# A fused attention, mixture-of-experts and feed-forward kernel: G's first columns by repeated products, five chunks of the row softmax earlier, all half-experts before the first turn, four w1 pieces ahead of the loads

## The chip, the cores and the metric

One core of a Trainium2 chip runs the whole program. The metric is the device time in microseconds (us) of one execution; lower is better. TensorE (PE) does the matmuls and the transposes, VectorE (DVE), ScalarE (ACT) and GpSimd (POOL) the rest, and SyncE (SP) issues all DMAs into one queue that 16 DMA engines serve.

## What is computed

```python
# attention: a linear recurrence over t, per batch and head (B=4, H=8, S=768, D=48)
cur = einsum('bhd,bhe->bhde', u * kt, vt); y[t] = einsum('bhd,bhde->bhe', rt, state + cur)
state = w * state + einsum('bhd,bhe->bhde', kt, vt)
# soft mixture of experts: N=3072 tokens, DM=384, E=8 experts of 4 slots, F1=1024
logits = x @ phi                                   # 3072 x 32
d = softmax over tokens;  slot_input = d.T @ x     # 32 x 384
slot_out[e] = relu(slot_input[e] @ w1[e]) @ w2[e]
c = softmax over slots (rows);  x2 = c @ slot_out
# feed-forward: F2=2048
h = x2 @ w_in;  g = elu(h);  out = g @ w_out
```

All data are float32. Since x2 = c @ slot_out has rank 32, the kernel never forms x2: it computes G = slot_out @ w_in (32 x 2048) and then h = c @ G.

## The kernel before

**Attention.** 24 units (6 chunks of 128 time steps, 4 batches each), `attend_chunk` on each engine, an order written out by hand with semaphores. SP's `load_chunk` (L364) loads for every unit one of 24 w1 pieces (`load_w1`, 512 KB), then r and k of the same batch in the next chunk (`load_r`, `load_k`, 192 KB each in runs of 192 bytes) and v of the batch before (`load_v`). In the last chunk the remaining four w1 pieces are loaded at once. GpSimd's `k_to_nat(un + 2)` scales k (k_nat), PE's `turn_k` turns it, GpSimd's `products` makes r*u*k, VectorE's `bonus_of` sums it, ScalarE's `diagonals` writes it into scores.

**Experts.** `slot_in` accumulates the slot inputs while the last exponentials are made. Then slot_T is ready and PE does `expert_in(g, n)`: group g of four experts, half n of the 1024 hidden columns, four experts side by side in the four 32-column groups of the array. Hidden values go through relu (ScalarE half 0, VectorE half 1), `expert_turn(g)` turns them, and hidden_T is copied out of PSUM by the same two engines. `turn_weights` turns the row-softmax weights into c_T, in the same PSUM banks 5 and 6 that `expert_turn(0)` uses. VectorE makes these weights in one go over all six chunks after slot_T (L1089 to L1110: maximum, shift, [exp on ScalarE], sum, epsilon, reciprocal, product, row_hi, two row_parts) and only then takes its half of hidden. The parts are float32r: c_T holds for each token four groups of 32 rows, high, high, low, low (row_parts[:, :, 0:2] is the high part, 2:4 the rest), so that one product with a G_T whose four groups are high, low, high, low gives the full precision.

**Change-over.** `expert_out` and `expert_out_turn` give slot_out_T. Four dummy products (L810) stand before the last turn. G is four products side by side for each c, one group of 512 columns in each 32-row group of bank 3 (L816 to L822). VectorE splits it into high and low (G_parts); columns 0 to 511 are spread over the four groups with a product with a 0/1 matrix (`spread_G`) and copied to G_T; the other 1536 columns are moved by 12 small DMAs (L440, G_moved[1..3]).

**Feed-forward.** For each of 6 chunks of 512 tokens (Fori over 1 to 4) and each of 16 blocks f of 128 columns: `ffn_in(i, f + 4)` (one 512-column product), exp and neg_part on ScalarE, elu, elu_hi, elu_lo on VectorE, then 12 products of 384 columns into four accumulators in banks 0 to 3 (hi*w_out_hi, hi*w_out_lo, lo*w_out_hi). Block 0 of chunk 0 is done in quarters of 128 tokens (`ffn_in_first`, `first_out_high`, `first_out_low`). During chunk 0 ScalarE makes w_out_hi and GpSimd w_out_lo, block by block.

## Time and profile before

| | |
|---|---|
| three timed runs | 404.45 us median (403.52 to 405.0) |
| profiled execution | 403.9 us, span 402.4 us |
| PE, DVE, ACT, POOL busy | 389.5, 267.5, 220.4, 103.6 us |
| PE busy in 20 to 40 us | 19.35 of 20 us |
| PE busy in 40 to 110 us | all 70 us; DMA share 0.97 to 1.03 |
| PE busy in 144 to 146 us | 0.86 of 2 us |
| PE busy in 180 to 182 us | 1.22 of 2 us |
| row maximum, row shift (six chunks) | 0.94, 0.96 us |
| split of G, first 128 columns | at 167.97 and 168.29, 0.29 us each |
| exp_h, neg_part of 128x512 | 0.60, 0.63 us |
| elu, elu_lo of 128x512 alone | 0.69, 0.69 us |
| the last turn of slot_out | from 164.33 us |
| landing of v, median | 5.5 us |
| DMA share in 15.5 to 17.5 us | 0.15 |

How to read the rows further down: a line of the timeline is start, duration, engine, line of the kernel, operation, what it writes and reads, its form, how many of them are merged, and in brackets the idle time before it and what ended that. A line of the chain is start, duration, what. PEclk is the share of full speed (2.4 GHz) that the clock had. PE's durations overlap, since matmuls are pipelined. A float32 product is two instructions on PE, a float32r product is one. A DMA's landing is counted from its issue.

### The profile page before, as it was taken

How to read it: one execution, taken by the hardware profiler on the slowest of the kernel's cores; microseconds unless marked ns; L12 is line 12 of the kernel's file. 1: busy time of each engine (PE TensorE's matmuls, PEld its weight loads, DVE VectorE, ACT ScalarE, POOL GpSimd, SP SyncE). 2: the span in 40 equal slices, each digit the busy share in tenths (PEclk: the TensorE clock that was granted, in tenths of full speed). 3: DMA queues.
4: the chain of work that ended last, by engine and by line, in shares of the span. 5: the costliest groups of instructions: out<-in, count | busy, mean ns of one | idle time of the engine just before them, and what ended most of it. 6: DMA issues, size and time to landing. Idle time of an engine off the chain costs nothing.

```text
span 402.4 us, 9718 instructions
## 1 busy us (share of the span) xinstructions
PE 389.5 (97%) x3584; PEld 345.7 (86%) x3584; DVE 267.5 (66%) x510; ACT 220.4 (55%) x505; POOL 103.6 (26%) x129
## 2 busy tenths in 40 slices
PE   7899999999999989998999999999999999999996
PEld 6788888888876444578999999999999999999996
DVE  5667777777764650189987767767767767767771
ACT  2687767676775123195655455554654464455441
POOL 5686767677850000144410000000000000000000
PEclk9699999999999999998999999999999999999999
DMA  7899999999999989930002000200200020002002
GB/s 127 175 256 233 234 230 218 225 235 231 218 319 383 411 329 375 382 95 0 2 0 81 0 2 0 78 0 0 78 0 0 0 78 0 0 0 80 0 2 80
DMA packets 87109, 51.87 MB, mean 129 GB/s; under 512 B 76960, under 2 KB 82208, under 8 KB 85664
## 3 DMA queue, kind: packets, MB, share of 16 engines
q1 hardware_dynamic: 87072, 51.38, 44.8%
q8 instruction: 24, 0.39, 0.4%
q14 instruction: 13, 0.11, 0.1%
HBM read 45.86 MB, written 4.72 MB: 126 GB/s over the span
## 4 chain that ended last, share of the span: by engine, by line
PE 86%; DVE 5%; ACT 3%; issue 3%; DMA 1%; POOL 1%; SPq 0%; DVEq 0%; ACTq 0%; POOLq 0%
PE psum L916 16%; PE psum L917 16%; PE psum L918 16%; PE psum L582 5%; PE psum L827 5%; PE psum L614 5%; PE psum L551 4%; PE psum L622 3%; PE psum L594 3%; PE psum L767 3%; PE psum L605 2%; PE psum L629 2%; ACT scores L1212 1%; DMA u_row<-in_u_dram 1%; PE psum L651 1%
## 5 line engine op out<-in xcount | busy, mean ns | idle before, releaser
L916 PE MATMUL psum<-w_out_hi,elu_hi 128*128 128x384 f32 x372 | 125.3, 337 | 1.4 <-DVE elu_lo L1168 1.4
L917 PE MATMUL psum<-w_out_lo,elu_hi 128*128 128x384 f32 x372 | 125.6, 338 | 0.0
L918 PE MATMUL psum<-w_out_hi,elu_lo 128*128 128x384 f32 x372 | 125.0, 336 | 0.0
L1334 ACT ACTIVATE exp_h<-psum 128x512 f32<-128x512 f32 x95 | 57.1, 601 | 98.6 <-PE psum L827 98.6
L1180 DVE SCALAR_TENSOR_TENSOR elu<-psum,neg_part 128x512 f32<-128x512 f32 x95 | 65.6, 691 | 57.6 <-ACT neg_part L1321 57.6
L917 PEld LDWEIGHTS psum<-w_out_lo,elu_hi 128*128 128x128 f32 x372 | 70.2, 189 | 3.7
L916 PEld LDWEIGHTS psum<-w_out_hi,elu_hi 128*128 128x128 f32 x372 | 70.3, 189 | 1.7 <-DVE elu_lo L1168 1.7
L1168 DVE TENSOR_TENSOR elu_lo<-elu,elu_hi 128x512 fp32r<-128x512 f32 x95 | 70.3, 740 | 0.1
L918 PEld LDWEIGHTS psum<-w_out_hi,elu_lo 128*128 128x128 f32 x372 | 70.3, 189 | 0.0
L1212 ACT ACTIVATE scores<-ident,bonus 128x128 f32<-128x128 f32 x192 | 58.7, 390 | 3.4 <-DVE bonus L959 3.3
L1321 ACT ACTIVATE neg_part<-exp_h 128x512 f32<-128x512 f32 x95 | 59.3, 625 | 0.1
L972 DVE COPY_PREDICATED scores<-mask,psum 128x512 f32<-128x512 uint32 x48 | 35.3, 740 | 27.3 <-ACT scores L1212 25.4
L1193 DVE CAST elu_hi<-elu 128x512 fp32r<-128x512 f32 x95 | 41.5, 437 | 0.1
L827 PE MATMUL psum<-c_T,G_T 128*128 (+1 forms) x95 | 37.1, 393 | 0.1
L532 POOL TENSOR_TENSOR w_out_lo<-w_out_raw,w_out_hi 128x384 fp32r<-128x384 f32 x16 | 17.4, 1107 | 58.9 <-ACT w_out_hi L1303 58.9
L582 PE MATMUL psum<-r_pair,k_pair 48*128 48x128 f32 x384 | 28.8, 291 | 1.1 <-DVE r_pair L966 0.9
L486 POOL TENSOR_TENSOR k_nat<-k_raw,k_table 128x384 f32<-128x384 f32 x23 | 23.0, 1002 | 22.2 <-PE psum L605 21.0
L614 PE MATMUL psum<-scores,v_sb 128*64 128x128 f32 x384 | 27.1, 285 | 0.0
L582 PEld LDWEIGHTS psum<-r_pair,k_pair 48*128 48x128 f32 x384 | 24.1, 193 | 3.3 <-DVE r_pair L966 2.1
L614 PEld LDWEIGHTS psum<-scores,v_sb 128*64 128x64 f32 x384 | 21.2, 140 | 4.2 <-issue 3.5
L1206 ACT COPY k_pair<-psum 128x512 f32<-128x512 f32 x23 | 13.4, 583 | 18.4 <-PE psum L551 18.4
L494 POOL TENSOR_TENSOR k_raw<-k_raw,u_row 128x384 f32<-128x384 f32 x22 | 22.2, 1007 | 3.2
(168 smaller groups left out, 418.8 us busy)
## 6 DMA issues: line engine op xcount, KB each, us to landing
w_sb<-in_moe_w_dram SPq DMA_DIRECT2D x24, 512.0 KB, 5.0
w<-in_moe_w_dram SPq DMA_DIRECT2D x8, 1536.0 KB, 9.0
r_raw<-in_r_dram SPq DMA_DIRECT2D x24, 192.0 KB, 4.8
k_raw<-in_k_dram SPq DMA_DIRECT2D x24, 192.0 KB, 4.8
v_sb<-in_v_dram SPq DMA_DIRECT2D x24, 192.0 KB, 5.5
out_dram<-out_sb SPq DMA_DIRECT2D x24, 192.0 KB, 1.9
w_in_sb<-in_moe_w_in_dram SPq DMA_DIRECT2D x3, 1024.0 KB, 12.5
w_out_raw<-in_moe_w_out_dram SPq DMA_DIRECT2D x4, 768.0 KB, 11.7
```

The lines of the kernel that those rows point to most:

```text
L582: m = pe.matmul(ps_A[two][:, a, :], k_pair[rows, i, a, :], r_pair[rows, i, a, :], start=True, stop=True)
L614: m = pe.matmul(ps_y[e0:e0 + HP, two, (a // 2) * P:(a // 2) * P + P], v_sb[:, b, h, :], scores[:, i, h, :], start=(first and a < 2), stop= ...
L827: pe.matmul(banks[4 + f % RING][:, :], G_T[:, f * P:(f + 1) * P], c_T[:, bass.ds(i * BANK, BANK)], start=True, stop=True).then_inc(ffn_don ...
L916: pe.matmul(acc, hi, w_out_hi[:, f, :], start=(f == 0), stop=False)
L917: pe.matmul(acc, hi, w_out_lo[:, f, :], start=False, stop=False)
L918: m = pe.matmul(acc, lo, w_out_hi[:, f, :], start=False, stop=(f == KF2 - 1))
L1168: dve.tensor_tensor(elu_lo[:, f % RING, :], elu[:, f % 2, :], elu_hi[:, f % RING, :].bitcast(F32), ALU.subtract).then_inc(lo_done, 1)
L1180: dve.scalar_tensor_tensor(out=elu[:, f % 2, :], in0=banks[4 + f % RING][:, :], scalar=0.0, in1=neg_part[:, f % 2, :], op0=ALU.max, op1=AL ...
L1193: dve.tensor_copy(elu_hi[:, f % RING, :], elu[:, f % 2, :]).then_inc(hi_done, 1)
L1212: m = act.activation(scores[:, i, h, :], ident[:, :], ACT.Copy, scale=bonus[:, i, h:h + 1])
L1321: act.activation(neg_part[:, f % 2, :], exp_h[:, f % 2, :], ACT.Relu, bias=1.0, scale=-1.0).then_inc(neg_ready, 1)
L1334: act.activation(exp_h[:, f % 2, :], banks[4 + f % RING][:, :], ACT.Exp).then_inc(exp_done, 1)
```

## The change

1. At the head SP loads w1 pieces 0 to 3 first, then in each unit piece un + 4; in the last chunk none.
2. The row softmax is made in two parts: chunks 0 to 4 (maximum and shift after y_done of all units, exp on ScalarE before exp_T, sum to reciprocal after fold_w, weights after slot_T) and then chunk 5; row_hi and row_parts as before over all.
3. `expert_in(1, 1)` comes before `expert_turn(0)`.
4. Three dummy products instead of four; those around the spread are gone.
5. w_in is loaded as columns 0 to 511 and columns 512 to 2047 instead of by c. G's columns 0 to 127 and 128 to 511 are computed four times, once in each group of partitions (`G_first`), so VectorE makes high and (in groups 1 and 3, by the column low_rows of -1 and 0) low in place. The other 1536 columns (`G_others`) are computed between ffn_in(0, 0) and ffn_in(0, 2), and split after block 0's elu_lo.
6. Block 0 of chunk 0 is done as a whole; block 0's fourth accumulator waits for G_parts; in chunk 0 elu_lo of a block follows its elu_hi at once. On ScalarE w_out_high(f) stands between the blocks' exp and neg.
7. Some tiles lie elsewhere (exp_h, elu, elu_hi, elu_lo), and semaphores are renamed.

```diff
@@ SP
+                    if first and b == 0:
+                        for n in range(B):
+                            load_w1(n)
                     if not last:
-                        load_w1(un)
-                    elif b == 0:
-                        for n in range(un, E * KD):
-                            load_w1(n)
+                        load_w1(un + B)
...
-            for c in range(KD):
-                sp.dma_start(w_in_sb[:, c, :], w_in_dram[:, c, :]).then_inc(w_in_loaded[c], 16)
+            for n, cols in enumerate((slice(0, BANK), slice(BANK, F2))):
+                sp.dma_start(w_in_sb[:, :, cols], w_in_dram[:, :, cols]).then_inc(w_in_loaded[n], 16)
...
-            sp.wait_ge(G_parts_ready, 4)
+            sp.wait_ge(G_parts_ready, 2)
@@ PE
             expert_in(1, 0)
+            expert_in(1, 1)
             expert_turn(0)
-            expert_in(1, 1)
...
-            for _ in range(4):
+            for _ in range(3):
                 pe.matmul(banks[6][:, 0:P], ones[:, :], ones[:, :], start=True, stop=True)
...
+            def G_first(bank, cols, c):
+                for j in range(GROUPS):
+                    m = pe.matmul(bank[j * GW:(j + 1) * GW, cols], slot_out_T[:, c], w_in_sb[:, c, cols],
+                                  start=(c == 0), stop=(c == KD - 1), skip_group_check=True)
+                return m
+
+            def G_others(c):
+                for n in range(1, F2 // BANK):
+                    m = pe.matmul(banks[3][(n - 1) * GW:n * GW, :], slot_out_T[:, c],
+                                  w_in_sb[:, c, n * BANK:(n + 1) * BANK],
+                                  start=(c == 0), stop=(c == KD - 1), skip_group_check=True)
+                return m
...
+            for c in range(KD):
+                m = G_first(banks[3], slice(0, P), c)
+            m.then_inc(G_first_done, 1)
+            G_first(banks[2], slice(P, BANK), 0)
             pe.wait_ge(cT_ready, UNITS // 4)
             pe.wait_ge(G_first_ready, 1)
+            ffn_in(0, 0)
+            G_first(banks[2], slice(P, BANK), 1)
+            G_first(banks[2], slice(P, BANK), 2).then_inc(G_first_done, 1)
+            pe.wait_ge(w_in_loaded[1], 16)
+            G_others(0)
+            G_others(1)
+            pe.wait_ge(G_first_ready, 2)
+            ffn_in(0, 1)
+            G_others(2).then_inc(G_done, 1)
+            for f in range(2, RING):
+                ffn_in(0, f)
...
+                    if first and f < RING:
+                        if f == 2:
+                            pe.wait_ge(G_moved[1], 16 * GROUPS)
+                            ffn_in(0, RING)
+                        elif f == 3:
+                            for n in range(RING + 1, 2 * RING):
+                                ffn_in(0, n)
...
+                            if f == 0 and b == B - 1:
+                                pe.wait_ge(G_parts_ready, 2)
@@ DVE
             attention(attend_chunk)
+            dve.wait_ge(y_done, UNITS)
+            row_shifts(EARLY, EARLY_CHUNKS)
             logits_T_to_sbuf(CHUNKS - 1)
...
             dve.tensor_tensor(fold_w[:, 1, :], fold_w[:, 1, :], fold[:, :], ALU.mult).then_inc(dve_step, 1)
+            row_inverses(EARLY)
...
+            row_weights(EARLY)
+            row_shifts(LATE, CHUNKS)
+            row_inverses(LATE)
+            row_weights(LATE)
...
+            for n, (bank, cols) in enumerate(((banks[3], slice(0, P)), (banks[2], slice(P, BANK)))):
+                dve.wait_ge(G_first_done, n + 1)
+                dve.tensor_copy(G_high[:, cols], bank[:, cols]).then_inc(G_high_ready, 1)
+                dve.wait_ge(G_high_ready, n + 1)
+                dve.wait_ge(low_rows_set, 3)
+                dve.scalar_tensor_tensor(out=G_T[:, cols], in0=G_high[:, cols].bitcast(F32), scalar=low_rows[:, :],
+                                         in1=bank[:, cols], op0=ALU.mult, op1=ALU.add).then_inc(G_first_ready, 1)
...
+                    if first and f < KF2 - 1:
+                        elu_lo_of(0, f, f)
+                    if first and f == 0:
+                        G_others_to_sbuf()
@@ ACT
+            act.wait_ge(rows_shifted, 1)
+            act.activation(row_w[:, 0:EARLY_CHUNKS * B, :], row_w[:, 0:EARLY_CHUNKS * B, :], ACT.Exp).then_inc(rows_exp, 1)
             act.wait_ge(top_ready, 2)
...
+            for f in range(RING):
+                exp_of(0, f, f < 2)
+                neg_of(f, f)
+                if f == 0:
+                    w_out_high(0)
+                if f < RING - 1:
+                    w_out_high(f + 1)
             chunks(act, ffn_group)
```

## Rows read from the trace of the kernel before

**Rows 1.** Chain that ended last, 186 to 400 us, shares by line
```profile
by line: PE psum L917 30.2%; PE psum L916 30.1%; PE psum L918 30.0%; PE psum L827 9.5%; ACT out_sb L1327 0.2%; issue 0.0%
```

**Rows 2.** Chain that ended last, in order of time, before expert_turn(0)
```profile
142.61 1.76 DVE row_parts L1108
144.40 0.70 DVE hidden L1117
145.14 1.16 PE psum L757 x8
```

**Rows 3.** Timeline of PE, expert_in and turn_weights: start, duration, engine, line, operation
```profile
136.00 7.93 PE L748 MATMUL psum<-w_sb,slot_T 128*32 128x512 f32 x72 [0.50 <-DVE slot_T L1083]
...
146.24 2.78 PE L748 MATMUL psum<-w_sb,slot_T 128*32 128x512 f32 x24
148.95 0.89 PE L782 MATMUL psum<-ident_r,row_parts 128*128 128x128 f32 x8
```

**Rows 4.** Timeline of DVE, 126 to 129 us
```profile
128.28 0.29 DVE L984 COPY logits_T<-psum 128x128 f32<-128x128 f32 x1 [2.27 <-PE psum L629]
```

**Rows 5.** Timeline, 163 to 168 us, dummy products, slot_out, G
```profile
163.33 1.16 PE L811 MATMUL psum<-ones 128*128 128x128 f32 x8
163.47 0.48 ACT L1298 COPY slot_out<-psum 128x384 f32<-128x384 f32 x1 [5.29 <-PE psum L767]
...
165.12 2.78 PE L819 MATMUL psum<-w_in_sb,slot_out_T 128*32 128x512 f32 x24 [0.30 <-DVE slot_out_T L1123]
```

**Rows 6.** Timeline of PE, first products of blocks 3 and 4, ffn_in(0, 9)
```profile
182.85 0.44 PE L916 MATMUL psum<-w_out_hi,elu_hi 128*128 128x384 f32 x1 [1.35 <-DVE elu_lo L1168]
...
186.84 0.34 PE L916 MATMUL psum<-w_out_hi,elu_hi 128*128 128x384 f32 x1
...
188.95 0.39 PE L827 MATMUL psum<-c_T,G_T 128*128 128x512 f32 x1
```

**Rows 7.** Timeline of PE, products of 32 columns by 128 and 386
```profile
127.12 1.08 PE L629 MATMUL psum<-y_T,phi_sb 128*32 128x128 f32 x32
...
131.20 2.16 PE L651 MATMUL psum<-x_sb,col_w 128*32 128x386 f32 x24
```

**Rows 8.** Timeline of DVE, an elu_hi beside GpSimd's w_out_lo
```profile
180.16 1.23 DVE L1193 CAST elu_hi<-elu 128x512 fp32r<-128x512 f32 x1
```

**Rows 9.** Issues by line, the moves to G_T from 173.5 us: issue to landing
```profile
DMA to landing us min/median/max: 2.0/2.0/2.0
```

**Rows 10.** The same: k issued at 17.7, w1 at 112.5 and 114.1/114.5, v at 115.1
```profile
DMA to landing us min/median/max: 4.3/4.3/4.3
...
DMA to landing us min/median/max: 5.1/5.1/5.1
...
DMA to landing us min/median/max: 6.2/6.7/7.3
...
DMA to landing us min/median/max: 8.0/8.0/8.0
```

**Rows 11.** Stretches: PE, PEld, DVE, ACT, POOL busy (instructions), PEclk, DMA share, GB/s
```profile
9.40:12.80 3.40, 1.15 (x9) 0.91 (x8) 3.39 (x6) 2.80 (x9) 3.08 (x3) 0.98 1.05 204
12.80:19.60 6.80, 6.67 (x62) 5.98 (x64) 3.61 (x7) 3.05 (x10) 3.56 (x5) 0.51 0.67 152
...
17.50:20.00 2.50, 2.50 (x36) 2.22 (x34) 0.89 (x2) 0.87 (x2) 0.21 (x1) 0.60 0.80 232
...
180.00:183.40 3.40, 1.76 (x9) 1.38 (x9) 3.40 (x5) 3.36 (x8) 3.40 (x3) 0.99 0.00 0
183.40:186.90 3.50, 3.50 (x13) 3.46 (x12) 3.50 (x7) 0.00 (x0) 1.42 (x2) 0.52 0.00 0
```

**Rows 12.** Timeline of POOL and DVE, k_nat, the product and the bonus of unit 4
```profile
24.14 1.00 POOL L486 TENSOR_TENSOR k_nat<-k_raw,k_table 128x384 f32<-128x384 f32 x1
...
26.38 1.01 POOL L496 TENSOR_TENSOR k_raw<-k_raw,r_raw 128x384 f32<-128x384 f32 x1
...
28.19 0.55 DVE L959 TENSOR_REDUCE bonus<-k_raw 128x8 f32<-128x384 f32 x1
```

More of the change, by code:

```diff
@@ L528, in _ @@
             pool.memset(slot_T[:, :, :, :], 0.0).then_inc(slot_T_cleared, 1)
+            pool.wait_ge(h_done, NG)
+            pool.memset(low_rows[:, :], 0.0).then_inc(low_rows_set, 1)
+            for n, j in enumerate(range(1, GROUPS, 2)):
+                pool.wait_ge(low_rows_set, n + 1)
+                pool.memset(low_rows[j * GW:(j + 1) * GW, :], -1.0).then_inc(low_rows_set, 1)
+            pool.wait_ge(low_rows_set, 3)
             for f in range(KF2):
@@ L827, in ffn_in @@
                 pe.matmul(banks[4 + f % RING][:, :], G_T[:, f * P:(f + 1) * P],
                           c_T[:, bass.ds(i * BANK, BANK)], start=True, stop=True).then_inc(ffn_done, 1)
-            def ffn_in_first(b):
-                pe.matmul(banks[4 + b][:, 0:P], G_T[:, 0:P], c_T[:, b * P:(b + 1) * P],
-                          start=True, stop=True).then_inc(h_first, 1)
-            def spread_G(bank, cols):
-                for part in range(2):
-                    m = pe.matmul(bank, spread[0:GW, part], G_parts[0:GW, part, cols],
-                                  start=(part == 0), stop=(part == 1))
-                m.then_inc(G_spread, 1)
@@ L842, in keep_clock_up_in @@
-            def keep_clock_up_in(bank, n):
-                for _ in range(n):
-                    pe.matmul(bank[:, 0:P], ones[:, :], ones[:, :], start=True, stop=True)
-            pe.wait_ge(spread_ready, 3)
-            keep_clock_up_in(banks[2], 6)
-            pe.wait_ge(G_parts_ready, 2)
-            spread_G(banks[0][:, 0:P], slice(0, P))
+            pe.wait_ge(soT_ready, 2)
+            pe.wait_ge(w_in_loaded[0], 16)
+            for c in range(KD):
+                m = G_first(banks[3], slice(0, P), c)
@@ L866, in first_out_low @@
-            def first_out_low(b):
-                pe.wait_ge(lo_first, b + 1)
-                return pe.matmul(banks[b][:, 0:DM], elu_lo[:, 0, b * P:(b + 1) * P], w_out_hi[:, 0, :],
-                                 start=False, stop=False)
-            pe.wait_ge(w_out_ready, 1)
-            first_out_high(0)
-            pe.wait_ge(G_rest_ready, 1)
-            for b in range(1, B):
-                pe.wait_ge(elu_first, b + 1)
-                ffn_in(0, b)
-                first_out_high(b)
-                first_out_low(b - 1)
@@ L1151, in first_lo @@
-            def first_lo(b):
-                dve.wait_ge(hi_first, b + 1)
-                return dve.tensor_tensor(elu_lo[:, 0, quarter(b)], elu[:, 0, quarter(b)],
-                                         elu_hi[:, 0, quarter(b)].bitcast(F32), ALU.subtract).then_inc(lo_first, 1)
-            first_elu(0)
-            first_hi(0)
-            dve.wait_ge(G_spread, 2)
-            dve.tensor_copy(G_T[:, P:BANK], banks[1][:, 0:BANK - P]).then_inc(G_rest_ready, 1)
-            for b in range(1, B):
-                first_elu(b)
-                first_lo(b - 1)
-                first_hi(b)
@@ L1287, in _ @@
                 weights_to_sbuf(n)
-            act.wait_ge(hT_done, 2)
-            act.activation(spread[0:GW, :, :, :], ones[0:GW, :].rearrange("p (q s) -> p q s", q=GROUPS).unsqueeze(1
-                           ).broadcast_to([GW, 2, GROUPS, GW]), ACT.Copy, scale=0.0).then_inc(spread_ready, 1)
-            act.wait_ge(spread_ready, 1)
-            for part in range(2):
-                act.copy(spread[0:GW, part, part::2, :],
-                         ident[0:GW, 0:GW].unsqueeze(1).broadcast_to([GW, 2, GW])).then_inc(spread_ready, 1)
             for g in range(NG):
```

194 lines of the change are left out of this document (73 added, 121 removed).

## The prediction

> **What bounds the kernel now.** I read the page first: TensorE (PE) is busy for 389.5 us of a span of 402.4 and its clock is full in nearly every slice. Then the chain that ended last: from 186 us on it is made of four matmul lines [rows 1], so from the first blocks of chunk 0 of the feed-forward part to the end nothing but matmul work sets the time, and the change leaves that work as it is. What can move is where PE waits, and there are four such places: the head (to about 33 us, where VectorE, ScalarE and GpSimd pass units of the attention on and PE follows), the end of the expert stage's first half near 144 us, the change-over at 163 to 165 us, and the start of the feed-forward part, 165 to 187 us. Between 33 and 112 us PE has no gap (the table of stretches above). I forecast each place by the delay or gain at its end; behind it everything moves as a block. The profiled execution took 403.9 us; its span is 402.4 and 1.5 lie around it, which I leave alone. The median of the three timed runs is 404.45, so 0.5 us above the profiled one; I sum against 403.9 and add the 0.5 at the end.
>
> **Row softmax and the order of the half-experts.** In the chain, VectorE's last row_parts (1.76 us) and then its own half of hidden (0.70) release expert_turn(0) at 145.14 [rows 2]. The three half-experts before it are 72 instructions, 18 sets, in 7.93 us, the fourth is 6 sets in 2.78 [rows 3], so a set takes 5.15 / 12 = 0.43 us and PE could turn at 136.0 + 7.7 + 0.2 = 143.9: it stands for 1.2 us. The change moves 5/6 of the row work forward. Row maximum and shift, 0.94 + 0.96 us for six chunks, are some 1.6 us for five, against the 2.27 us that VectorE stood before logits_T [rows 4]; they can start with y_done at 126.5 and end near 128.1, before 128.28. If the GpSimd memset beside them stretched them by 0.3 us, the transposed maximum would still be ready before PE ends slot_in(1). ScalarE's exp (0.7 us by size) fits before exp_T at 129.12. The sum, epsilon and reciprocal (some 1.25 us) fall between 131.8 and den_cols at 133.46. I cost all this at nothing. What is left after slot_T, counted by size (0.8 weights, about 1.4 for the late chunk with its exp, 0.6 + 0.9 and [rows 2] 1.76 for the parts), ends near 141.4 instead of 144.4. Then hidden no longer waits for VectorE.
>
> But the stall isn't simply gone: with expert_in(1, 1) ahead, PE does 24 sets, 10.3 us from 136.0, and turns at 146.4; after the turn (1.2 us) it has nothing until hidden_T is copied out of banks 5 and 6, 0.7 us as hidden [rows 2], which expert_in(1, 1) hides today. The weights' turn starts at 146.4 + 1.2 + 0.7 + 0.1 = 148.35 instead of 148.95 [rows 3]. **Gain 0.6 us** (0.4 to 0.8); what is late next is that copy. h_done(2) comes 2.7 us sooner, so SP issues w2_7 and w_in sooner, and nothing on PE waits for them in either kernel: G's products begin with slot_out_T, not with w_in [rows 5]. w_in now comes by columns (0.75 MB, then 2.25 MB of the same 3 MB), issued sooner; its second part is needed only at 167.5.
>
> **Three dummy products in place of four.** Eight instructions run from 163.33 to 164.5 and the turn's begin at 164.33, while slot_out is ready at 163.95 [rows 5]. With six the turn follows slot_out. **Gain 0.15 us** (0 to 0.25).
>
> **G's first columns.** Let t = 0 be the first G product, 165.12 before [rows 5] and 164.35 after. Before, all of G (2.8 us), a split, a product with spread, a copy, and quarters of block 0 led to the first w_out product at 7.2; block 3 waited 1.35 us for elu_lo until 182.85, and block 4's first product started at 186.84, so at 21.7 [rows 6].
> After, step by step. G_first for 128 columns: 24 instructions at 1.08/32 us each (the form of L629 [rows 7]), so 0.8; VectorE's two operations are each 0.29 long and 0.32 apart, as the split at 167.97 is, G_T's first block is ready at 1.6. ffn_in(0, 0) ends at 2.05; exp (0.60) and neg (0.63), both in the table, to 3.4. PE meanwhile goes on with bank 2 (2.16/3 us per c of 386 columns [rows 7]) to 3.3, so VectorE's 0.55 + 0.55 for these columns run from 3.4 to 4.55 and stand ahead of elu(0) in its queue: this wait is new and costs elu(0) 1.2 us. elu, hi and lo (0.69, 0.43, 0.70, hi held up by w_out_lo(1) on GpSimd) take it to 7.0. PE does G_others(0), (1) (2 x 0.86), ffn_in(0, 1), G_others(2), ffn_in(0, 2), (0, 3): to 6.9. Block 0 starts there; its fourth accumulator needs bank 3, which VectorE has read (two operations of 0.7 after lo(0), the second beside a GpSimd operation) at 8.6. Block 0 ends at 9.75, block 1 at 12.4 after hi(1) at 10.3. SP can issue the G_T moves only at 8.65 (before at 169.67, so 4.55): four at 0.62 us plus 2.0 to landing [rows 9] give 12.7 (4.05 later), so ffn_in(0, 4) waits 0.3 us. Blocks 2 and 3, 2.1 us each, and four ffn_in bring block 4's first product to 18.1.
> **Gain 21.7 - 18.1 = 3.6 us**, of which 1.7 is that block 3 ran at half clock before: from its first product to block 4's 3.99 us, from block 4's to block 5's 2.34 (188.95 + 0.23) [rows 6]. The range is 1.9 (clock falls here again, or VectorE beside GpSimd needs up to 1.23 for a hi [rows 8]) to 4.4. In the sum above each change between 32-column products and 128-column ones has 0.13 us, from the end of L748's six sets at 146.24 + 2.58 = 148.82 to L782's start at 148.95 [rows 3]; the change has four more. The Trainium skill (TensorEngine Tiling (Array Packing), Key Properties) says that changing the tiling mode drains TensorE. It speaks against this interleaving; by the row the drain is worth 0.5 us in all, and without it the gain would be 4.1.
> low_rows is three tiny GpSimd memsets after 146 us, long before use. The first w_out_high now waits for neg(0) instead of the transfer; it and w_out_lo(0), 0.5 + 1.0, are ready at 5.0, before block 0.
>
> **Four w1 pieces at the head.** In the code SP now issues five pieces instead of one ahead of r, k of unit 4 and v of unit 3, and all run in one queue. The rows show that this queue is served in order: in the last chunk four pieces go ahead of v, and v then takes 8.0 us to land where the median of all is 5.5 [rows 10]. They also show the price of a piece: the first of the four lands 5.1 us after 112.47, the last 7.3 us after 114.5, so three more pieces take 4.3 us, 1.4 each [rows 10]; four take 5.7. Some is absorbed, since the DMA share is 0.80 in 17.5 to 20 us [rows 11]: 5.2 to 5.7 later. k of unit 4 lands at 17.66 + 4.3 = 22.0 today [rows 10], then at 27.2 to 27.7. GpSimd uses it at 24.14, and the products behind it end at 27.39, 0.8 us before VectorE takes their bonus at 28.19 [rows 12]; PE turns that k_nat at 26.06, 0.9 after it is written. So bonus and turn_k come 2.3 to 2.8 us late, and with them ScalarE's diagonals and all that follows. I take **2.6 us of loss**. k of units 5 and 6 is then on time for a schedule 2.6 us later (26.0 + 5.5 = 31.5 against 28.23 + 1.0 + 2.6), and the queue's lead is worked off after that. What the pieces are moved away from, the 112 to 122 us stretch, gives nothing back: no row waits for w1, w2 or v there. Bounds: 0 (if the transfers didn't queue) and 5.7.
> While it waits, PE does one turn of r and little else in some 3 us. In 9.4 to 12.8 us it was busy 1.15 of 3.4 us, and in 180 to 183.4 1.76 of 3.4; behind both the granted clock was half (1.2 GHz), for 6.8 and 3.5 us [rows 11]. I expect the same once: 3.4 us at half clock, 1.7 us of matmul work less the 0.2 us slack of a unit, **1.5 us of loss**.
>
> **Sum.** 403.9 - 0.6 - 0.15 - 3.6 + 2.6 + 1.5 = 403.6, and 0.5 for the median: 404.1 us.
>
> **Rivals** (all with the 0.5).
> A. The clock stays full at the head: 402.6. For it: the waits are two of a little over 1 us, with a turn between them. Against: the two stretches above were no thinner. The Trainium skill (TensorE: Matmul & The Clock Gate, What's actually happening) lets the clock fall only behind a stretch without work; by that rule this case holds, though before 183.4 the trace shows matmuls on both sides of a 1.35 us wait and a fall all the same.
> B. Slower: the lead in the queue is charged in full. Place: units 4 to 7. If k of units 5 to 7 also lands later than the shifted schedule wants it (one unit's transfers already take about as long as the unit, DMA share about 1.0 in the table of stretches), PE pays 5.7 instead of 2.6: 407.2. It decides if k of unit 6 lands after 37 us.
> C. The pieces cost nothing because DMA takes them in the gap at 15.5 to 17.5 us (share 0.15): no loss and no clock fall, 400.0. Against it: that gap is the time to set up the first piece.
> D. The feed-forward start gives half: the clock falls there or hi waits for GpSimd: gain 1.8 instead of 3.6, 405.9.
>
> **Chances.** Forecast 0.38, A 0.20, B 0.17, C 0.13, D 0.12. A measurement of this kernel can tell about 0.5%, 2.0 us, from no change, so faster is below 402.4 and slower above 406.5. Faster: C, 0.4 of A and a tail of the forecast, 0.26. Slower: B for the most part and some of D, 0.19. The rest, 0.55, is within 0.5%. The range goes from 400.6, which leaves most of C out, to 407.0, which leaves half of B out.
>
> **What would show it.** In the trace after: a wait of k_nat (L486's line) for k_raw's DMA at 24 to 28 us and PE's first units 2.6 us later; granted clock half near 28 to 33 us; no wait before expert_turn(0) but 0.7 us before the weights' turn; from the first G product to block 4's first product 18.1 us and full clock. I am wrong if k_nat doesn't wait, or if these two lengths differ by over 1 us.

## The result: slower, and the profile after

| | before | after |
|---|---|---|
| median of 7 runs each | 404.06 us (403.52 to 405.0) | 407.93 us (405.9 to 409.55) |
| profiled execution, its span | 403.9, 402.4 us | 408.18, 406.5 us |
| slot_T ready, first expert_in | 136.00 us | 143.24 us |
| from there to the first G product | 29.12 us | 28.19 us |
| from there to block 4's first product | 21.72 us | 17.85 us |
| pitch of a feed-forward block | 2.32 us | 2.34 us |

The ratio is 1.0081, 95% interval 1.0051 to 1.0111: slower by 3.3 us (2.1 to 4.5), where 404.1 was forecast. The two profiles account for it: 7.24 us lost up to slot_T, 0.93 gained in the expert stage, 3.87 gained at the start of the feed-forward part, 1.85 lost from block 4's first product to the last product (92 blocks), 0.2 gained at the tail. That is +4.1 in span.

**The head.** GpSimd, then PE, timeline of the changed kernel:

```profile
28.61 0.99 POOL L487 TENSOR_TENSOR k_nat<-k_raw,k_table 128x384 f32<-128x384 f32 x1 [5.01 <-DMA k_raw<-in_k_dram]
33.50 1.00 POOL L487 TENSOR_TENSOR k_nat<-k_raw,k_table 128x384 f32<-128x384 f32 x1 [1.13 <-PE psum L614]
...
26.29 0.66 PE L560 MATMUL psum<-ident,r_raw 128*128 128x128 f32 x4 [0.91 <-DMA r_raw<-in_r_dram]
29.66 1.11 PE L560 MATMUL psum<-ident,k_nat 128*128 128x128 f32 x4 [2.71 <-POOL k_nat L487]
37.02 1.06 PE L560 MATMUL psum<-ident,k_nat 128*128 128x128 f32 x4
43.63 0.60 PE L560 MATMUL psum<-ident,k_nat 128*128 128x128 f32 x4
```

k_nat of unit 4 waits for k's transfer, as forecast, but is 4.5 us later than in [rows 12]. This transfer stands in the chain that ended last, and behind its k_nat the chain is matmul work until 60 us:

```profile
19.70 8.84 DMA k_raw<-in_k_dram
```

So k landed at 28.5 us, 6.6 later than the 22.0 of the prediction: 2.0 since SP issued it later, 4.5 for its longer way. The turns of k in the kernel before, units 4 and 6:

```profile
26.06 0.60 PE L551 MATMUL psum<-ident,k_nat 128*128 128x128 f32 x4
36.40 0.60 PE L551 MATMUL psum<-ident,k_nat 128*128 128x128 f32 x4
```

Against these turn_k of unit 4 is 3.6 us late and that of unit 6 (43.63) 7.2, and so is everything up to slot_T. Between them lies this, in the table of stretches (columns as in [rows 11]):

```profile
22.10:25.50 3.40, 3.19 (x53) 2.70 (x52) 2.32 (x6) 2.69 (x8) 1.50 (x2) 1.00 1.05 385
25.50:28.90 3.40, 0.66 (x4) 0.42 (x4) 2.35 (x4) 1.03 (x4) 0.29 (x1) 0.98 1.12 257
28.90:32.30 3.40, 2.64 (x20) 2.31 (x22) 0.45 (x1) 0.58 (x1) 3.18 (x4) 0.50 1.09 231
32.30:35.70 3.40, 3.40 (x38) 3.08 (x35) 0.72 (x3) 2.93 (x9) 2.07 (x3) 0.50 0.96 246
35.70:39.10 3.40, 3.40 (x24) 3.07 (x24) 2.71 (x5) 0.58 (x1) 1.55 (x2) 0.52 0.91 228
39.10:42.50 3.40, 3.40 (x78) 2.88 (x76) 1.37 (x3) 2.89 (x9) 2.17 (x3) 1.00 1.02 207
```

Behind a stretch with PE busy for 0.66 of 3.40 us the granted clock is half (1.2 GHz) for some 10.2 us, three times what I had put in the sum. It stays half though PE was busy again without a gap in the second and third of these stretches.

**Expert stage and feed-forward start.** PE, timeline:

```profile
143.24 10.51 PE L757 MATMUL psum<-w_sb,slot_T 128*32 128x512 f32 x96 [0.50 <-DVE slot_T L1101]
153.68 1.16 PE L766 MATMUL psum<-ident,hidden 128*128 128x128 f32 x8
155.72 0.84 PE L791 MATMUL psum<-ident_r,row_parts 128*128 128x128 f32 x8 [0.88 <-DVE hidden_T L1125]
...
171.43 0.84 PE L827 MATMUL psum<-w_in_sb,slot_out_T 128*32 128x128 f32 x21 [0.30 <-DVE slot_out_T L1129]
...
183.82 0.50 PE L841 MATMUL psum<-c_T,G_T 128*128 128x512 f32 x1 [0.51 <-DMA G_T<-G_parts]
...
189.05 0.39 PE L841 MATMUL psum<-c_T,G_T 128*128 128x512 f32 x1
191.39 0.40 PE L841 MATMUL psum<-c_T,G_T 128*128 128x512 f32 x1
```

No wait stands before expert_turn(0) and 0.88 us before the weights' turn. Block 4 starts 0.23 us after the row at 189.05, so at 189.28. The granted clock stays full from 39.1 us to the end. And the next ffn_in comes 2.34 us later. In the kernel before, from the ffn_in at 188.95 [rows 6] to the next, it is 2.32, and so in every further block:

```profile
191.27 0.39 PE L827 MATMUL psum<-c_T,G_T 128*128 128x512 f32 x1
```

No step of the prediction had that.

### The profile page after: what moved, and what is told of

Same layout as the page of the kernel before. It is cut to its first block, busy times and chain, and to the rows that moved or that the text cites. A ratio compares the mean times of both kernels' runs of the same rounds, so it can differ in the third digit from the quotient of the medians.

```text
span 406.5 us, 9727 instructions
## 1 busy us (share of the span) xinstructions
PE 392.3 (97%) x3597; PEld 346.9 (85%) x3597; DVE 267.5 (66%) x508; ACT 220.0 (54%) x496; POOL 103.2 (25%) x132
## 4 chain that ended last, share of the span: by engine, by line
PE 87%; SPq 5%; DMA 3%; DVE 2%; ACT 1%; issue 1%; POOL 0%; DVEq 0%; ACTq 0%; POOLq 0%
PE psum L905 16%; PE psum L907 16%; PE psum L906 16%; PE psum L841 5%; PE psum L623 5%; PE psum L591 5%; PE psum L560 4%; PE psum L631 3%; PE psum L603 3%; PE psum L776 3%; PE psum L757 3%; DMA k_raw<-in_k_dram 2%; PE psum L614 2%; PE psum L638 1%; SPq L359 1%; PE psum L660 1%
## 5 line engine op out<-in xcount | busy, mean ns | idle before, releaser
L1154 DVE TENSOR_TENSOR elu_lo<-elu,elu_hi 128x512 fp32r<-128x512 f32 x96 | 67.1, 698 | 0.6
L1175 DVE CAST elu_hi<-elu 128x512 fp32r<-128x512 f32 x96 | 43.7, 455 | 0.6
L591 PE MATMUL psum<-r_pair,k_pair 48*128 48x128 f32 x384 | 29.7, 297 | 0.8 <-DVE k_pair L997 0.3
L591 PEld LDWEIGHTS psum<-r_pair,k_pair 48*128 48x128 f32 x384 | 25.0, 199 | 3.0 <-DVE r_pair L955 1.3
```

The source lines that it names most:

```text
L591: m = pe.matmul(ps_A[two][:, a, :], k_pair[rows, i, a, :], r_pair[rows, i, a, :], start=True, stop=True)
L1154: dve.tensor_tensor(elu_lo[:, f % RING, :], elu[:, f % 2, :], elu_hi[:, f % RING, :].bitcast(F32), ALU.subtract).then_inc(lo_done, 1)
L1175: dve.tensor_copy(elu_hi[:, f % RING, :], elu[:, f % 2, :]).then_inc(hi_done, 1)
```

## Experiments: the head

All times are medians; the kernel before ran beside each group at 403.8 to 404.3 us.

**w1_back.** The changed kernel with the w1 loads as before:

```diff
-                    if first and b == 0:
-                        for n in range(B):
-                            load_w1(n)
                     if not last:
-                        load_w1(un + B)
+                        load_w1(un)
+                    elif b == 0:
+                        for n in range(un, E * KD):
+                            load_w1(n)
```

> The changed kernel with w1 issued as before (one piece per unit, the last four in the last chunk), all else of the change kept. Theory 1, the head: in the profile slot_T is ready 7.24 us later than before and everything from there to block 4 of the feed-forward part gains 4.80 us, so without the pieces at the head slot_T is where it was and the time is the changed kernel's 407.9 less about 7.2, so 400.7 us (1.0% below before). Theory 2, the head's delay is mostly chance of that profile (the loads of other units and the clock): a gain of 4.1 or less against the changed kernel, 403.8 us. Side question, the pitch of a block of the feed-forward part (2.32 us before, 2.34 after): theory a, the place of the elu buffers: 2.34 here too, 400.7; theory b, the chip or the execution: 2.32 here, and the time is 1.9 lower, 398.9.

Measured: 403.54 us (402.18 to 404.6), ratio to before 0.9974 (0.9954 to 0.9995). slot_T is ready at 137.01 us and no k_nat waits for a transfer. So the rest of the change is a gain, but of 1 us; the number is nearer to theory 2 (403.8) than to theory 1 (400.7). The pitch is 2.34 us here too, as theory 1 had counted. What theory 1 had not counted is 2.7 us in this profile. slot_T is 1.0 us later than in the kernel before, all of it there by turn_k of unit 4 (27.18 us against 26.06), though both load alike; the other profiles with this w1 schedule have slot_T between 135.5 and 137.0, so this goes with the execution. And a clock fall has come in that the changed kernel's profile did not have:

```profile
133.70:137.10 3.40, 2.40 (x23) 1.54 (x16) 2.11 (x8) 0.58 (x1) 0.00 (x0) 1.00 0.98 407
137.10:140.50 3.40, 3.40 (x20) 1.15 (x23) 2.82 (x9) 0.50 (x2) 0.00 (x0) 0.52 1.02 436
```

From slot_T to the first G product it took 29.87 us instead of 28.19: 1.7 us for 3.4 us at half clock. The times of its 12 runs don't show this price: the seven with a mean clock of 0.991 or more have a median of 403.9 us, the five at 0.987 one of 403.4. So 1.7 us explains the profile, not the median. From G to block 4 it took 17.89 us, as in the changed kernel.

**w1_head_only.** The kernel before with the opposite edit.

> The kernel before with four w1 pieces ahead of the loads of unit 4 as the only edit. Theory 1: k_nat of unit 4 waits for k's transfer (it lands near 28.6 us instead of 22.0), the granted clock is half for about 10 us from 28.5 us on, slot_T comes 7.2 us later, and nothing behind it absorbs any of it: 404.1 + 7.2 = 411.3 us. Theory 2 (the loss stems from the pieces together with another part of the change): less than 4 us of loss, under 408. Block pitch 2.32 us if the elu buffers' place matters, since they are where they were.

Measured: 411.48 us (four runs, 409.13 to 412.64), ratio 1.0163 (1.0118 to 1.0209); pitch 2.32 us. The price of the pieces is as theory 1 says, but the way is not: the clock is half for 3.4 us behind unit 4 (30.8 to 34.2 us), not for 10. In the waits of GpSimd (total, times, longest) and in its timeline:

```profile
POOL k_nat L486 <- DMA k_raw<-in_k_dram: 27.8, 20, 4.0
```
```profile
28.75 0.99 POOL L486 TENSOR_TENSOR k_nat<-k_raw,k_table 128x384 f32<-128x384 f32 x1 [3.97 <-DMA k_raw<-in_k_dram]
33.86 1.00 POOL L486 TENSOR_TENSOR k_nat<-k_raw,k_table 128x384 f32<-128x384 f32 x1 [1.34 <-DMA k_raw<-in_k_dram]
...
49.01 1.01 POOL L486 TENSOR_TENSOR k_nat<-k_raw,k_table 128x384 f32<-128x384 f32 x1 [1.63 <-DMA k_raw<-in_k_dram]
...
119.07 1.00 POOL L486 TENSOR_TENSOR k_nat<-k_raw,k_table 128x384 f32<-128x384 f32 x1 [0.40 <-DMA k_raw<-in_k_dram]
```

k is late in all 20 units. Against before (24.14, 43.21 and 109.66 us) k_nat is 4.6 us late in unit 4, 5.8 four units later and 9.4 near the end; slot_T comes at 143.86, 7.9 late. In the changed kernel's profile only unit 4 waited. And the changed kernel's median is only 4.4 us above that of w1_back, where the same pieces cost 7.2 here. That opened the question what the half clock there really cost.

**clock_held** and **clock_held9.** The changed kernel with dummy products where PE waits for r and k of unit 4:

```diff
+                    if first and b == 2:
+                        pe.wait_ge(k_ready, un + 2)
+                        for _ in range(6):                       # clock_held9: 3
+                            pe.matmul(banks[1][:, 0:P], ones[:, :], ones[:, :], start=True, stop=True)
                     if not (last and b >= 2):
                         turn_r(un + 2)
+                    if first and b == 2:
+                        for _ in range(18):                      # clock_held9: 9
+                            pe.matmul(banks[1][:, 0:P], ones[:, :], ones[:, :], start=True, stop=True)
...
                         turn_k(un + 2)
```

> The changed kernel with 6 dummy products of 128 columns ahead of turn_r of unit 4 and 18 more between it and turn_k (about 0.9 and 2.6 us at full clock), where PE waits for r and k. Theory 1: the arrival of k costs 3.6 us (turn_k of unit 4 at 29.66 instead of 26.06) and the half clock from 28.9 to 39.1 us another 3.6. With the clock held the turn stays at about 29.7, granted clock 1.0 from there on, slot_T is 3.6 us late instead of 7.24, and the time is 407.9 - 3.6 = 404.3 us. Theory 2: behind unit 4 the transfers are the bound (k of units 5 to 7 late too), and the clock only fills the wait: slot_T is as late as in the changed kernel, 407.9 us, and k_nat of unit 5 or 6 waits for k's transfer.

Measured: 406.88 us (405.99 to 410.99), ratio 1.0089 (1.0058 to 1.012), slot_T at 141.03. The 18 dummies lasted to 31.6 us and were themselves the wait. PE is 5.0 us late at unit 6 (turn_k at 41.42) and still 5.0 late at the end of the attention, although k_nat waits for a transfer 11 times. The next run has fewer dummies.

> As clock_held, with 3 and 9 dummy products instead of 6 and 18: there one dummy took 0.22 us, the 18 lasted until 31.6 us, and turn_k of unit 4 came 2 us later than k_nat was ready (28.53), so the dummies themselves were the wait. Now they last 0.7 and 2.0 us. Theory 1 (the arrival of k costs 3.6 us, the half clock behind it another 3.6): turn_k of unit 4 near 29.7 us, granted clock 1.0 behind it, slot_T 3.6 us later than before (139.6), time 404.3 us. Theory 2 (transfers bind behind unit 4): slot_T at 143 us, 407.9.

Measured: 406.61 us (405.0 to 408.06), ratio 1.0064 (1.0034 to 1.0095). turn_k of unit 4 at 30.04 us, the granted clock full from 22 us to the end, and slot_T nevertheless at 143.12 (clock held) against 143.24 (half clock for 10 us). The waits for k, and turn_k of units 6 and 23:

```profile
POOL k_nat L487 <- DMA k_raw<-in_k_dram: 26.6, 20, 2.4
```
```profile
39.82 0.60 PE L560 MATMUL psum<-ident,k_nat 128*128 128x128 f32 x4
125.44 0.60 PE L560 MATMUL psum<-ident,k_nat 128*128 128x128 f32 x4
```

Against the kernel before (36.40 and 118.31) that is 3.4 us late at unit 6 and 7.1 at unit 23. In the changed kernel it was 7.2 at unit 6 and at unit 23. My split, 3.6 for the late k and 3.6 for the clock, falls: neither run had the 139.6 us of theory 1. In this profile waits for transfers bring the second half back unit by unit; so half clock and late transfers overlap and are not to be added. How much of it comes back differs: in clock_held's profile nothing did behind unit 6, and slot_T came 2.2 us sooner than in the changed kernel. By the medians the held clock is worth 1.1 us (clock_held) and 1.3 (clock_held9), by the ratios to the kernel before -0.3 and 0.7, which is within the noise. The changed kernel has executions like these by itself: with mean clocks of 0.990 and 0.992 it took 406.1 and 405.9 us.

**lead2.** The changed kernel with a lead of two pieces (`range(2)`, `load_w1(un + 2)`, two pieces left for the last chunk).

> The changed kernel with two w1 pieces more at the head instead of four (the other two go into the last chunk). Four made k of unit 4 land 6.6 us later, so 1.65 each; k_nat had 2.1 us of slack and turn_k another 0.9 behind it. Theory 1, a threshold: k lands 3.3 us later, near 25.3, turn_k of unit 4 comes 0.3 us late, PE stays busy enough for the full clock, and the time is that with w1 as before, 403.5 us (within 0.6). Theory 2, proportional: half of the loss, 405.7 us. Theory 3, the clock falls for any wait at this place: turn_k under 1 us late but half clock for 3.4 us or more from 28.5 us on, 405 us.

Measured: 403.67 us (401.18 to 405.43), ratio 0.9983 (0.9951 to 1.0015), within noise of w1_back. turn_k of unit 4 waits for nothing (26.30 us) and the clock doesn't fall there. So for unit 4 theory 1 holds. But k_nat waits for its transfer in 19 units (23.1 us in all), and slot_T comes at 138.26: two pieces use up the slack that four overdraw.

**front4.** The kernel before, four pieces ahead of unit 4's loads and none with units 5 to 7:

```diff
+                    if first and b == 0:
+                        for n in range(B):
+                            load_w1(n)
+                    elif first:
+                        pass
-                    if not last:
+                    elif not last:
                         load_w1(un)
```

> The kernel before with four w1 pieces ahead of the loads of unit 4 but none with units 5 to 7, and one per unit from there on, so that the queue carries no more than before from unit 7 on. In w1_head_only k_nat waited for k's transfer in 20 of 20 units and slot_T came 7.9 us late, though k_nat of unit 4 was only 4.6 late. Theory 1, the lead is charged through: the transfers of a unit fill the unit's time, so four extra pieces stay ahead of every k until they are given back in the last chunk. Then here, where they are given back by unit 7, k_nat waits in unit 4 and perhaps 5 and hardly later; turn_k of unit 4 is 2.0 us late (three pieces of 1.65 less 3.0 of slack), nothing is added behind 45 us, and slot_T is 2 us late (up to 5.6 if the clock falls): 406 us, at most 409.7. Theory 2, the waits of later units have nothing to do with the lead (slower transfers in those executions): k_nat waits in most units here too and slot_T comes over 5 us late with the clock full.

Measured: 404.08 us, ratio 1.0008 (0.998 to 1.0035). One wait, 1.5 us, in unit 4; turn_k of unit 4 at 26.90 (0.84 late), slot_T at 136.94 (0.94 late), clock full behind 20 us. The same four pieces at the head cost next to nothing if the queue gets the time back by unit 7. Theory 1 holds, and the first estimate of 2.0 was too high: three pieces more moved k_nat of unit 4 by 1.7 us only. In this profile the clock also stayed full at the start of the feed-forward part, where it fell in the profile of the kernel before; that gave 1.4 us back.

**half_pieces.** w1_head_only with 256 KB pieces behind the five full ones at the head; the other halves are loaded after the last chunk.

> w1_head_only with five full w1 pieces at the head as there, but half pieces (256 KB) with the later units and the other halves behind the last chunk's loads. Theory 1, the attention runs at the pace of the transfers once the queue has its lead, since a full piece with r, k and v fills a unit's time: with half pieces the queue works its lead off, k_nat waits for k's transfer in units 4 to 7 at most, and nothing is added to PE's lateness behind 45 us (w1_head_only: 20 waits, 3 us added). Theory 2, each k is late for another reason than the pieces' bytes (the order of the queue, SP): the waits go on behind unit 8. The time itself says little, since w1 and w2 then come late for the expert stage.

One execution, 405.91 us. Two waits, in units 4 and 5; from there the lateness is constant, and slot_T is 2.53 us late (138.53). The queue now has air (first before, then half_pieces, DMA share second to last):

```profile
80.00:100.00 20.00, 20.00 (x345) 17.40 (x345) 14.65 (x30) 14.20 (x41) 14.88 (x18) 1.00 1.03 236
```
```profile
80.00:100.00 20.00, 20.00 (x352) 17.56 (x349) 14.16 (x28) 14.66 (x43) 14.87 (x17) 1.00 0.80 175
```

So it is the bytes: in the attention a full piece with r, k and v (1088 KB) takes as long as the unit does on PE. Four units take PE 19.4 us here, 4.85 each, and 1088 KB in 4.85 us are 230 GB/s, which is what the queue moved in the kernel before at a share of 1.0 (229 in 40 to 110 us, 236 above). These runs got a lead back only where pieces were left out.

## Experiments: the pitch of a block

**layout_only, layout_hi, layout_lo.** The kernel before with buffers placed as the changed kernel has them, no instruction changed:

```diff
-        cursor[0] = W_IN_AT
+        cursor[0] = W2_LAST_AT
         exp_h = place("exp_h", [P, 2, BANK], F32)
+        elu_hi = place("elu_hi", [P, RING, BANK], F32R)
+        cursor[0] = W2_LATE_AT
         elu = place("elu", [P, 2, BANK], F32)
-        elu_hi = place("elu_hi", [P, RING, BANK], F32R)
         elu_lo = place("elu_lo", [P, RING, BANK], F32R)
```

> The kernel before with exp_h and elu_hi placed in w2_7's space, elu and elu_lo in w2_2's, as the changed kernel has them, no instruction changed. Theory a, the place of these buffers sets the pitch of the feed-forward blocks: 2.34 us a block instead of 2.32, 96 blocks, so 1.9 us slower: 406.0 us. Theory b, the pitch belongs to the chip or the execution, or to another part of the change: the same pitch and time as before, 404.1 us.

> The kernel before with exp_h and elu_hi alone in w2_7's space; elu and elu_lo where they were. The pitch of the feed-forward blocks was 2.32 us before and 2.34 with all four buffers moved. Theory 1, it depends on where elu_hi lies (8 of the 12 products of a block load it as their stationary tile): 2.34 us. Theory 2, it depends on elu or elu_lo: 2.32 us. If both contribute, 2.33 here and in the other run. One look; the pitch decides.

> The kernel before with elu and elu_lo alone in w2_2's space, near the low end of the memory; exp_h and elu_hi where they were. Theory 1 (elu_hi's place decides): 2.32 us a block. Theory 2 (elu or elu_lo): 2.34 us. If both contribute, 2.33.

Measured: layout_only 405.67 us (12 runs, 404.23 to 407.46), ratio 1.0043 (1.0023 to 1.0064). ffn_in, one per block, in the timelines of layout_hi and then layout_lo:

```profile
252.05 0.39 PE L832 MATMUL psum<-c_T,G_T 128*128 x1
254.37 0.39 PE L832 MATMUL psum<-c_T,G_T 128*128 x1
```
```profile
252.06 0.39 PE L832 MATMUL psum<-c_T,G_T 128*128 x1
254.40 0.40 PE L832 MATMUL psum<-c_T,G_T 128*128 x1
```

2.34 us in layout_only (2.33 and 2.35 by turns) and layout_lo, 2.32 in layout_hi. Moving elu and elu_lo to the low end costs 0.02 us in every block, 1.9 us over 96; layout_only's ratio gives 1.7 (0.9 to 2.6). In the profiles of all kernels with elu_lo there the blocks average 2.34, in all others 2.32.

**mid_lo, mid_hi, elu_low.** w1_back with the buffers elsewhere: mid_lo has elu at 92,672 and elu_lo at 96,768 bytes, mid_hi elu_lo at 158,976 and elu_hi at 96,768, elu_low elu at the low end (30,848) and elu_lo at 96,768. out_sb goes to w2_2's space.

> The changed kernel with w1 as before; elu and elu_lo moved from w2_2's space (30,848 to 43,136 bytes) to 92,672 and 96,768, exp_h and elu_hi stay in w2_7's space, out_sb goes to w2_2's space. The pitch of a feed-forward block was 2.34 us with elu and elu_lo at the low end, 2.32 with them at 179,456 and 191,744, and elu_hi's place made no difference. Theory 1, it is the low end that costs: 2.32 us here, 1.9 us in all. Theory 2, only the high end is good, or it is the place relative to another buffer: 2.34. One look; the pitch decides.

> As mid_lo, but elu_lo in w2_7's space (158,976) and elu_hi at 96,768; elu at 92,672, exp_h as before, out_sb in w2_2's space. Theory 1, elu_lo at the low end costs, elu_hi's place doesn't matter: 2.32 us a block. Theory 2, elu's own place matters (it is in the middle in both): 2.34 in both. If elu_hi in the middle costs where it did not at 158,976, this run alone is 2.34 or more. One look; the pitch decides.

> mid_lo with elu alone back at the low end (30,848), elu_lo at 96,768. Theory 1, it is elu_lo's place (4 of a block's 12 products load it as their stationary tile, VectorE writes it): 2.32 us a block. Theory 2, it is elu's place (only VectorE reads and writes it): 2.34. One look; the pitch decides.

2.32 us a block in all three, here in elu_low:

```profile
253.09 0.39 PE L841 MATMUL psum<-c_T,G_T 128*128 x1
255.41 0.39 PE L841 MATMUL psum<-c_T,G_T 128*128 x1
```

So elu_lo's place decides: 34,944 bytes is slow, 96,768, 158,976 and 191,744 are not. elu lay at 30,848, right before it, in every slow kernel; elu alone at the low end costs nothing (elu_low), and elu_lo alone there was not tried. Why the place matters, no run tells. One execution each: 398.53, 398.9 and 400.74 us. mid_hi gave another thing away. Its granted clock is full from the first instruction on, also in 12.8 to 19.6 us, which [rows 11] show at half, and yet slot_T is at 135.87 us, where before had 136.00:

```profile
9.40:12.80 3.40, 1.15 (x9) 0.91 (x8) 3.37 (x7) 2.48 (x9) 3.07 (x3) 1.00 1.06 213
12.80:19.60 6.80, 6.33 (x99) 5.77 (x100) 4.59 (x10) 5.89 (x18) 5.49 (x7) 1.00 0.74 171
```
```profile
POOL k_nat L486 <- DMA k_raw<-in_k_dram: 23.4, 20, 2.4
```

With a quicker head PE only runs into the transfers: k_nat waits in 20 units with the w1 schedule of before. Transfers and PE bound the attention together.

## Experiments: the order of the half-experts, and the best version

**order_back.** w1_back with `expert_turn(0)` again ahead of `expert_in(1, 1)`.

> The changed kernel with w1 as before and expert_turn(0) again ahead of expert_in(1, 1), the early row softmax kept. Theory 1: with the rows' parts done before hidden is needed, the turn follows the third half-expert with no wait (slot_T + 7.93 us, before 9.14 with a wait of 1.22) and expert_in(1, 1) hides the copy of hidden_T that PE waits 0.88 us for in the changed kernel; from slot_T to the first G product 27.6 us instead of 28.2 in the changed kernel (29.1 before): 0.6 us faster than w1_back, 402.9. Theory 2: what gained was the order; with the old order hidden of the third half-expert comes too late, PE waits over 0.5 us ahead of expert_turn(0), and the stretch takes 28.8 us or more. (In w1_back's profile the clock fell for 3.4 us in this stretch; lengths are compared where it is full.)

Measured: 401.29 us (399.93 to 404.33), ratio 0.9936 (0.9903 to 0.9969). Its profile has the same fall of the clock behind slot_T as w1_back's, so the two compare: 29.28 us from slot_T to the first G product against 29.87, the 0.6 us of theory 1, and no wait before the turn or the weights. The median moved by 2.3 us (1.5 by the ratios to the kernel before); 0.6 of it is explained, the rest lies within the spread of the executions (399.9 to 401.9 us with a mean clock of 0.990 or more, 402.5 to 404.3 at 0.987).

**best** and **best_held.** best is order_back with mid_lo's buffers. best_held adds dummy products in PE's two waits ahead of slot_T:

```diff
+            for _ in range(2):
+                pe.matmul(banks[7][:, 0:P], ones[:, :], ones[:, :], start=True, stop=True)
             pe.wait_ge(dve_step, D_DENCOLS)
...
+            for _ in range(2):
+                pe.matmul(banks[7][:, 0:P], ones[:, :], ones[:, :], start=True, stop=True)
             pe.wait_ge(w1_loaded, 16 * E * KD)
```

> What the runs so far point to, together: the changed kernel with w1 as before, expert_turn(0) ahead of expert_in(1, 1) as in order_back, and the buffers as in mid_lo. If the parts add up: from slot_T to the first G product 27.6 us (29.1 before), from there to block 4 17.9 us (21.7 before, 20.4 where the clock stayed full), 2.32 us a block. Against before that is 1.5 + 2.4 to 3.8, so 399.9 at most and near 399 us; order_back's median of 401.3 less 1.9 gives 399.4. If they don't add (one hides another), not under 401.

> best with two dummy products of 128 columns (0.23 us each) in PE's wait for den_cols and two in its wait for slot_T (0.45 and 0.50 us there). In best's profile the granted clock was half from 136.1 to 139.5 us, behind a stretch with PE busy 2.69 of 3.40 us, and slot_T to the first G product took 29.3 us; in mid_lo the same stretch of 2.70 was followed by the full clock. Theory 1, the fall hangs on these waits: clock full there in every execution (mean clock 0.992 or more), 27.6 us from slot_T to G, 1.7 us faster than best, 398.9. Theory 2, it hangs on something else (where the waits lie, or by chance): the fall still comes in most executions, time as best (400.6).

best: 400.57 us (398.26 to 401.27), ratio 0.9919 (0.9887 to 0.9951), between the 399.9 and the 401 of the expectation. The lengths are as expected (17.83 us from G to block 4, 2.32 a block), but slot_T to G takes 29.3 us with the clock half again. best_held: **398.17 us** (397.84 to 399.12), ratio **0.9861** (0.9836 to 0.9886), 1.4% faster than before. The same stretches in best and in best_held:

```profile
132.70:136.10 3.40, 2.69 (x24) 1.57 (x16) 2.07 (x8) 0.58 (x1) 0.00 (x0) 1.00 0.98 414
136.10:139.50 3.40, 3.11 (x16) 0.92 (x20) 2.85 (x9) 0.50 (x2) 0.00 (x0) 0.54 1.03 437
```
```profile
132.70:136.10 3.40, 3.35 (x28) 2.52 (x20) 2.07 (x9) 0.58 (x1) 0.00 (x0) 1.00 1.01 422
136.10:139.50 3.40, 3.40 (x34) 1.28 (x36) 2.82 (x10) 0.50 (x2) 0.00 (x0) 1.00 1.01 430
```

All five executions have a mean clock of 0.991, and they differ by 1.3 us where best's differ by 3.0. Four dummies of 0.23 us are worth 2.4 us by the medians and 1.5 in the spans of the two profiles, 1.4 of it from slot_T to G: 27.85 us instead of 29.26. The 27.6 of theory 1 was missed by 0.25; expert_out took 8.19 us for its first 96 instructions here and 7.95 in best.

```profile
136.26 7.93 PE L758 MATMUL psum<-w_sb,slot_T 128*32 128x512 f32 x72
164.11 1.51 PE L830 MATMUL psum<-w_in_sb,slot_out_T 128*32 128x128 f32 x32 [0.30 <-DVE slot_out_T L1132]
```

## Why the prediction was wrong

**Four w1 pieces at the head: the step that failed.** Forecast 2.6 + 1.5 = 4.1 us, measured 7.24 in the changed kernel's profile and 7.2 by w1_head_only's median, but only 4.4 between the medians of w1_back and the changed kernel. So the miss at this step is 3.1 us by the first two and 0.3 by the last; w1_back's own profile has 2.7 us of its own late head and clock fall in it. Three things in the step:
- The arrival. 5.2 to 5.7 us later was worked out, 6.6 measured. turn_k came 3.6 late instead of 2.6.
- "The queue's lead is worked off after that." That was the error. SP's issues of k for units 5 and 6, before and then changed:

```profile
21.45 0.58 SPq L355 DMA_DIRECT2D k_raw<-in_k_dram  x1
25.68 1.45 SPq L355 DMA_DIRECT2D k_raw<-in_k_dram  x1
```
```profile
26.72 1.72 SPq L356 DMA_DIRECT2D k_raw<-in_k_dram  x1
31.55 0.58 SPq L356 DMA_DIRECT2D k_raw<-in_k_dram  x1
```

  With 4.5, 5.2 and twice 5.1 us to landing, k landed 5.9 and 5.8 us later in these units, so nothing had been worked off (SP's instruction for v, which stands ahead of unit 5's loads, took 5.1 us instead of 1.9). The step compared unit 5 only and found it in time. In the kernel before k of unit 6 lands at 30.9 and its k_nat starts at 32.52, so the same sum gives 30.9 + 5.5 = 36.4 against 32.52 + 1.0 + 2.6 = 36.1, too late. There was no air in the queue: I had the DMA share of 0.97 to 1.03 in the table, and read it as "one unit's transfers already take about as long as the unit" only for rival B. front4 (0.9 us) and half_pieces (2.5 us, the 2.6 of the forecast) show what the step described: a head start that is given back. Rival B named the mechanism, with 5.7 us, and I gave it 0.17. Its sign, k of unit 6 after 37 us, came in w1_head_only (k_nat waited until 38.80). In the changed kernel itself that k landed at 36.7 and nothing waited for it, since half clock had made PE later still.
- The clock. One stretch of 3.4 us and 1.5 us of loss were assumed, 10.2 us came, and turn_k went from 3.6 to 7.2 us late in them. But with the clock held slot_T was 0.1 to 2.2 us sooner only. Charging it on top of the arrival was wrong in kind. Rival A (clock full at the head, 402.6) had the same fault: the executions with the clock nearly full took 406.

**Row softmax, order, dummies: right.** Forecast 0.6 + 0.15, measured 0.93. The wait for hidden went, the copy of hidden_T is late next (0.88 us against 0.8 forecast), as the step said. What it didn't say is that the order takes back a part of what the early rows give: with the old order best_held gains 1.3 us at full clock (27.85 against 29.12), and order_back 1.5 with the 1.7 us of its clock fall taken off.

**G's first columns: right, in part by chance.** Forecast 18.1 us, measured 17.85 in the changed kernel, 17.83 to 17.89 in w1_back, mid_lo and best. The wait for the G_T moves was 0.51 against 0.3. But the kernel before takes 21.7 us only where its clock falls there: in layout_only and front4, whose instructions there are the same, it stays full and the length is 20.3. So 2.5 us are the change's, and 1.4 depend on the execution; I had counted 1.7 as certain. The length came out 0.25 shorter than the sum with the 0.5 us for the four switches between tiles of 32 and 128 columns and 0.25 longer than without them. It doesn't decide about them: what ends the wait at 183.82 is the transfer, 12.4 us after the first G product where the sum had 12.7. The switches themselves look as priced: at 173.58, 176.72, 177.14 and 178.13 us the next product starts 0.07 us before the end printed for the one before, as at 148.95 in [rows 3], where products of one tiling start 0.16 to 0.18 us before it (178.71, 174.90). These ends are modelled, so this is a hint and no measurement.

**Not in the sum at all: 1.9 us from elu_lo's place.** The second step that failed: the change moves exp_h, elu, elu_hi and elu_lo, and I put this term at nothing without a word. Nothing in the trace of before could have given the price, but it should have had a bound on either side like the other terms.

The range (400.6 to 407.0) cut B in half and allowed no unknown beside the named cases. With the 7.2 us measured for the pieces the sum would have been 403.9 - 4.35 + 7.2 + 0.5 = 407.3, and with 1.9 for elu_lo's place 409.2. Measured were 407.93: the sum had 0.7 us too little gain elsewhere in the profile, and the kernel before was 0.16 us above its profiled execution in the median, not 0.5.

## What to carry over

Before a load is moved forward in a queue, read the queue's busy share over the whole stretch in which the lead lasts: at the share of 1.0 here the units behind it paid, and only transfers left out later gave it back. Do the sum for each unit behind it, not for the first one only. Compare lengths between two kernels at the same granted clock, and ask in how many executions the clock falls before a fall is put in a sum; a few dummy products in short waits ahead of a dense stage settled it in best_held. A buffer's new place is an edit like any other.

## What was unexpected of the hardware

- The clock's answer to much the same activity is not the same: behind 9.4 to 12.8 us with PE busy 1.15 of 3.40 us it was half for 6.8 us in before and full in mid_hi; behind 2.7 of 3.40 us ahead of slot_T it was half in best and full in mid_lo. Where it stayed full, no fall marks where the stretch should be cut, so that the two are alike is shown for these cuts only. Behind 3.35 it stayed full in best_held. The Trainium skill (TensorE: Matmul & The Clock Gate, What's actually happening) names the half clock as the state after an idle stretch. These traces don't agree: the falls came behind stretches with PE busy for a fifth to four fifths.
- A tile that is loaded as the stationary side of 4 of 12 products makes each block 0.02 us (0.9%) longer at byte 34,944 of the partition than at 96,768, 158,976 or 191,744. The cause is open.
- The executions of one kernel spread over 1.3 us (best_held) to 5 us (clock_held). Part of it goes with the mean clock in order_back, none of it in w1_back; the rest was not followed up.
